# Two tap additions of the third unit moved to accumulating transfers, with a new order of loads and of the first units

### Which function is being tuned?

```python
w = np.exp(weight_gen - np.max(weight_gen, axis=-1, keepdims=True))
w = w / (np.sum(w, axis=-1, keepdims=True) + 1e-09)
x_pad = np.concatenate([np.zeros((B, 6, D), np.float32), x], axis=1)
x_unf = x_pad[:, np.arange(S)[:, None] + np.arange(7)[None, :], :].reshape(B, S, 7, 8, 24)
x = np.einsum('bshk,bskhg->bshg', w, x_unf).reshape(B * S, D)
h = x @ w_in
out = (h * (1.0 / (1.0 + np.exp(-h)))) @ w_out
```

### What does the change do?

The two additions of operation 2 for unit 2 (three terms added onto three others, 128 partitions x 1152 elements each) are made by two transfers on GpSimd's queue that add into their destination. The two halves of unit 2 get separate term buffers, the second of them in the space of the loaded `w_in`. The order of much of units 0 and 1 changes too: all four products of unit 2 now stand in unit 0, the remaining four additions in unit 1; unit 1's turn goes from j = 3 to j = 8. The loads of `w_out` come after the first swaps, half on SyncE's queue; ACT rounds `w_out` between its first hidden values instead of before them; the halo loads, the first `w_in` load and the identity are reordered.

```diff
-    FIRST_STEPS = 4 * WIDE
-    FIRST_CONV_AFTER = {1: (2,), 3: (3, 4)}
-    FIRST_TURN, SPLIT_OUT_AFTER, FIRST_SPLIT = 3, 7, 9
-    ROUND_OUT_AFTER, FIRST_ROUND = 11, 12
-
-    NEXT_WIDE = 2
-    WIDE_AT_1 = [1] * 8 + [0] * 8
-    TURN_1, SPLIT_1 = 7, 10
-    SHIFT_1, EXP_1 = 12, 15
+    NEXT_OPS = (0, 0), (0, 1), (1, 0), (1, 1), (0, 3), (0, 4), (1, 3), (1, 4)
+    FIRST_STEPS = 2 * WIDE + len(NEXT_OPS)
+    FIRST_CONV_BEFORE, FIRST_CONV_AFTER = (), {1: (2, 3), 3: (4,)}
+    FIRST_TURN, FIRST_SPLIT = 8, (9, 10)
+    SPLIT_OUT_AFTER = {2: 0, 8: 1}
+    ROUND_OUT_AFTER, FIRST_ROUND = {3: 0, 9: 1}, 11
+
+    FIRST_NEXT_WIDE = {13: 2, 15: 2}
+    WIDE_AT_1 = [0] * 6 + [1, 1, 0, 2] + [0] * 6
+    TURN_1, ROUND_1, SPLIT_1 = 9, 10, (10, 11)
+    SHIFT_1, EXP_1 = 11, 15
...
+        wide_left = w_in_raw[:, :, :].rearrange("p s f -> p (s f)")[:, 0:K * TD // 2].rearrange("p (k d) -> p k d", k=K)
+        next_buffers = wide_left, wide
...
@@ sync @@
             sp.wait_ge(first_high_ready, 2)
             move_rem(sp, x_high[0], LEFT, first_high_rem_moved)
+            load_w_out(sp, 0)
...
@@ gpsimd @@
             nc.gpsimd.memset(identity[:, :], 0.0).then_inc(identity_set, 1)
+            pool.wait_ge(halo_zeroed, 1)
+            for lane in HALO_BY_POOL:
+                load_halo(pool, lane, halo_by_pool)
+            load_w_in(pool, 0, 1)
             pool.wait_ge(identity_set, 1)
...
-            for n in range(OUT_HALVES):
-                load_w_out(n)
...
                 move_rem(pool, x, n, early_low_rem_moved[unit])
+                if unit == 0:
+                    load_w_out(pool, 1)
+                if unit == 1:
+                    for n, taps in enumerate(next_buffers):
+                        pool.wait_ge(conv_steps, 2 * WIDE + 2 * (n + 1))
+                        pool.dma_start(taps[:, 0:3, :], taps[:, 3:6, :], accum_op=ALU.add).then_inc(taps_added[n], 16)
...
@@ scalar @@
             take_low(0)
             take_low(1)
+            round_in(2)
+            round_first_x(X_MAIN)
+            round_first_x(X_REM)
             take_low(2)
-            round_first_x(X_MAIN)
             take_low(3)
-            round_first_x(X_REM)
-            round_in(2)
...
-            round_out(0)
...
             for j in range(CH):
                 first_hidden(j)
-                if j == ROUND_OUT_AFTER:
-                    round_out(1)
+                if j in ROUND_OUT_AFTER:
+                    round_out(ROUND_OUT_AFTER[j])
...
@@ vector @@
                     if j == FIRST_TURN:
                         turn_x(1, RIGHT, 2 * WIDE)
-                    if j == SPLIT_OUT_AFTER:
-                        split_out(1)
-                        split_out_rem(1)
-                    if j == FIRST_SPLIT:
-                        split_x(1, 0, RIGHT)
-                dve.wait_ge(x_loaded[1], 16)
-
-                dve.wait_ge(x_turned_ready, 2 * 2)
-                for op_no in range(NEXT_WIDE):
-                    next_wide(op_no)
+                    if j in SPLIT_OUT_AFTER:
+                        split_out(SPLIT_OUT_AFTER[j])
+                        split_out_rem(SPLIT_OUT_AFTER[j])
+                    if j in FIRST_SPLIT:
+                        split_x_part(1, 0, RIGHT, (X_MAIN, X_REM)[FIRST_SPLIT.index(j)])
+                    if j in FIRST_NEXT_WIDE:
+                        if done == 0:
+                            dve.wait_ge(x_loaded[1], 16)
+                            dve.wait_ge(x_turned_ready, 2 * 2)
+                        for op_no in range(done, done + FIRST_NEXT_WIDE[j]):
+                            next_wide(op_no)
+                        done += FIRST_NEXT_WIDE[j]
 
             def next_wide(no):
-                conv_wide((2 + no // WIDE) * WIDE, 1, COL_HALVES[no // WIDE], no % WIDE)
+                side, op_no = NEXT_OPS[no]
+                needed = {0: (conv_steps, 2 * WIDE), 3: (taps_added[side], 16), 4: (conv_steps, 2 * WIDE + no)}.get(op_no)
...
+                conv_wide(2 * WIDE, 1, COL_HALVES[side], op_no, next_buffers[side], needed)
```

More of the change, by code:

```diff
@@ L97, in conv_mlp_program @@
     CONV_AT_T2 = [2, 2, 1, 0, 1, 2, 1, 1] + [0] * 8
-    assert NCONV == 2 * K - 1 == sum(NEXT_AT) + sum(CONV_AT) and NEXT_WIDE + sum(WIDE_AT_1) == 2 * WIDE
+    assert NCONV == 2 * K - 1 == sum(NEXT_AT) + sum(CONV_AT) and sum(FIRST_NEXT_WIDE.values()) + sum(WIDE_AT_1) == len(NEXT_OPS)
     assert NCONV == sum(CONV_AT_T1) == sum(NEXT_AT_T1) + sum(CONV_AT_T2)
@@ L198, in conv_mlp_program @@
         x_loaded = [sem(f"x_loaded{b}") for b in range(2)]
+        taps_added = [sem(f"taps_added{n}") for n in range(2)]
         w_in_rounded = sem("w_in_rounded")
@@ L235, in conv_mlp_program @@
         HALO = PAD * DQ
-        HALO_BY_SP, HALO_BY_ACT, HALO_BY_POOL = range(1, 4), range(4, 6), range(6, BATCH_L)
+        HALO_BY_SP, HALO_BY_ACT, HALO_BY_POOL = range(1, 3), range(3, 6), range(6, BATCH_L)
         X_FIRST = 16 * (1 + len(HALO_BY_SP))
@@ L253, in out_half, with load_w_out @@
             return w.rearrange("p (r c) d -> p r c d", r=2)[:, :, n * chunks:(n + 1) * chunks, :]
+        def load_w_out(queue, n):
+            for raw, given in ((w_out_raw, w_out_main), (w_out_rem_raw, w_out_rem_cols)):
+                queue.dma_start(out_half(raw, n), out_half(given.rearrange("p (c d) -> p c d", c=CH), n)
+                                ).then_inc(w_out_loaded[n], 16)
         def swap(queue, x, n, moved):
@@ L345, in pair @@
                     n = RIGHT if first and half == 0 else WHOLE
+                    if first:
+                        moves(t, half, n, True)
                     if not last:
-                        sp.wait_ge(conv_steps, (WIDE + 2, 3 * WIDE + 2)[half] if first else muls_done(t))
+                        sp.wait_ge(conv_steps, (WIDE + 2, 2 * WIDE + 4)[half] if first else muls_done(t))
                         load_x(t + 2, half)
@@ L353, in pair @@
                             load_gen(i + 1)
-                    moves(t, half, n, first)
+                    if not first:
+                        moves(t, half, n, False)
                     if not (first and half == 0):
@@ L384, in _ @@
                                     base=0, channel_multiplier=1).then_inc(identity_set, 1)
[L385 to L388, removed]
+            for n in range(1, PIECES):
                 load_w_in(pool, n, 1)
-            for n in range(OUT_HALVES):
-                load_w_out(n)
             for unit in range(EARLY):
@@ L674, in _ @@
             act.dma_start(x_win[0][:, HALO:HALO + TD // 2], x_lanes[:, 0:TD // 2]).then_inc(x_loaded[0], 16)
+            act.wait_ge(cols_set, 2)
+            nc.scalar.activation(warm_exp[:, :], sign_cols[:, :], ACT.Exp)
             act.wait_ge(halo_zeroed, 1)
@@ L679, in _ @@
             act.dma_start(gen[:, first:], gen_lanes[:, first:2 * JH * K]).then_inc(gen_loaded, 16)
-            act.wait_ge(cols_set, 2)
-            nc.scalar.activation(warm_exp[:, :], sign_cols[:, :], ACT.Exp)
             act.wait_ge(zeros_set, 1)
@@ L725, in _ @@
                 first_hidden(j)
-                if j == ROUND_OUT_AFTER:
-                    round_out(1)
+                if j in ROUND_OUT_AFTER:
+                    round_out(ROUND_OUT_AFTER[j])
                 if j == FIRST_ROUND:
                     round_x(1, 0, RIGHT)
-            unit_steps(1, RIGHT, (1, WHOLE), round_at=SPLIT_1, exp=(1, EXP_1))
+            unit_steps(1, RIGHT, (1, WHOLE), round_at=ROUND_1, exp=(1, EXP_1))
             unit_steps(2, WHOLE, (0, WHOLE), round_at=ROUND_X_T1, parts=0)
@@ L799, in by_head, with conv_wide @@
                 return rows.rearrange("p (m g) -> p m g", g=G)
-            def conv_wide(steps_done, half, n, op_no):
+            def conv_wide(steps_done, half, n, op_no, wide=wide, needed=None):
                 a, b = rows_of(n).start, rows_of(n).stop
                 done = slice(a * DQ, b * DQ)
-                if op_no == 0 and steps_done:
+                if op_no == 0 and steps_done and needed is None:
                     dve.wait_ge(conv_steps, steps_done)
@@ L818, in conv_wide @@
                     to, other = ((slice(0, 3), slice(3, 6)), (slice(0, 3, 2), slice(1, 7, 5)))[op_no - 2]
-                    dve.wait_ge(conv_steps, steps_done + op_no)
+                    dve.wait_ge(*(needed or (conv_steps, steps_done + op_no)))
                     nc.vector.tensor_tensor(wide[:, to, :], wide[:, to, :], wide[:, other, :], ALU.add).then_inc(conv_steps, 1)
                 else:
-                    dve.wait_ge(conv_steps, steps_done + op_no)
+                    dve.wait_ge(*(needed or (conv_steps, steps_done + op_no)))
                     nc.vector.tensor_tensor(conv[:, done], wide[:, 0, :], wide[:, 2, :], ALU.add).then_inc(conv_steps, 1)
@@ L873, in split_first_hidden, with split_x_part @@
                                         ).then_inc(g_low_ready, 1)
+            def split_x_part(unit, half, n, slot):
+                dve.wait_ge(x_high_ready, 2 * unit + (slot - 1))
```

(45 more changed lines are left out.)

### What did one profiled run look like?

The page is one execution under the profiler, slowest core; times in us unless marked ns, Lnnn a source line. Parts: engine busy times, 40 slices in busy tenths (PEclk is TensorE's granted clock), DMA queues, the critical chain, the costliest instruction groups (busy, mean ns, idle before and its releaser), DMA issues.

```text
span 1135.3 us, 24997 instructions
## 1 busy us (share of the span) xinstructions
PE 1119.9 (99%) x10066; PEld 930.0 (82%) x10066; DVE 908.9 (80%) x1343; ACT 661.4 (58%) x1254; POOL 17.3 (2%) x36
## 2 busy tenths in 40 slices
PE   6999999999999999999999999999999999999998
PEld 5988888888888888888888888888888888888886
DVE  7989878788787877878878788887878778788753
ACT  5666646564565656556565465645656565565553
POOL 4100000000000000000000000000000000000000
PEclk8999999999999999999999999999999999999999
DMA  6222122212122211222211222121222112221010
GB/s 203 56 54 78 54 65 71 79 45 64 42 71 79 71 42 52 57 79 71 68 45 52 65 71 79 43 67 41 71 79 71 42 52 57 79 71 40 27 52 15
DMA packets 34662, 71.61 MB, mean 63 GB/s; under 512 B 6240, under 2 KB 10192, under 8 KB 34576
## 3 DMA queue, kind: packets, MB, share of 16 engines
q1 hardware_dynamic: 32640, 66.21, 19.9%
q0 software_dynamic: 1344, 3.45, 1.1%
q10 hardware_dynamic: 592, 0.60, 0.2%
HBM read 24.10 MB, written 12.58 MB: 32 GB/s over the span
## 4 chain that ended last, share of the span: by engine, by line
PE 94%; DVE 4%; ACT 1%; DMA 1%; ACTq 0%; SPq 0%; issue 0%
PE h_bank L441 15%; PE h_bank L418 15%; PE h_bank L420 15%; PE out_a L455 10%; PE out_a L459 10%; PE out_b L468 10%; PE out_b L470 10%; PE out_a L457 10%; DMA x_high<-x_high 1%; DVE g_low L884 1%; DVE terms L815 1%; DVE terms L845 0%; DVE terms L820 0%; PE h_bank L503 0%; PE h_bank L599 0%; DVE conv L850 0%
## 5 line engine op out<-in xcount | busy, mean ns | idle before, releaser
L634 ACT ACTIVATE g_full<-h_bank 128x512 f32<-128x512 f32 (+1 forms) x512 | 305.3, 596 | 437.3 <-PE h_bank L441 437.3
L884 DVE TENSOR_TENSOR g_low<-g_full,g_high 128x512 fp32r<-128x512 f32 (+1 forms) x512 | 345.4, 676 | 210.0 <-ACT g_high L635 209.9
L635 ACT ACTIVATE g_high<-h_bank 128x512 fp32r<-128x512 f32 (+1 forms) x512 | 306.8, 599 | 0.0
L418 PE MATMUL h_bank<-x_high,w_in_high 64*128 64x512 f32 (+1 forms) x1536 | 296.2, 383 | 0.6 <-DMA x_high<-x_high 0.6
L420 PE MATMUL h_bank<-x_high,w_in_low 64*128 64x512 f32 (+1 forms) x1536 | 296.1, 383 | 0.0
L441 PE MATMUL h_bank<-x_low,w_in_high 64*128 64x512 f32 (+1 forms) x1536 | 213.7, 383 | 0.0
L455 PE MATMUL out_a<-g_high,w_out_high 64*128 64x512 f32 (+1 forms) x1056 | 203.0, 381 | 1.3 <-DVE sum_a L890 0.8
L459 PE MATMUL out_a<-g_low,w_out_high 64*128 64x512 f32 (+1 forms) x1056 | 202.5, 380 | 0.0
L457 PE MATMUL out_a<-g_high,w_out_low 64*128 64x512 f32 (+1 forms) x1056 | 202.5, 380 | 0.0
L468 PE MATMUL out_b<-g_high,w_out_rem 64*128 64x512 f32 (+1 forms) x1056 | 202.2, 380 | 0.0
L470 PE MATMUL out_b<-g_low,w_out_rem 64*128 64x512 f32 (+1 forms) x1056 | 202.2, 380 | 0.0
(11 more groups left out here) (101 smaller groups left out, 495.2 us busy)
## 6 DMA issues: line engine op xcount, KB each, us to landing
x_win<-in_x_lanes SPq DMA_DIRECT2D x31, 528.0 KB, 3.7
x_high<-x_high SPq DMA_DIRECT2D x124, 128.0 KB, 2.9
x_low<-x_low SPq DMA_DIRECT2D x120, 128.0 KB, 3.0
out_lanes<-rows_out SPq DMA_DIRECT2D x31, 384.0 KB, 2.3
gen<-in_gen_lanes SPq DMA_DIRECT2D x15, 224.0 KB, 3.7
w_out_raw<-in_w_out_main POOLq DMA_DIRECT2D x2, 512.0 KB, 6.2
w_in_raw<-in_w_in_main POOLq DMA_DIRECT2D x8, 64.0 KB, 3.3
w_out_rem_raw<-in_w_out_rem POOLq DMA_DIRECT2D x2, 256.0 KB, 8.0
```

Source lines behind the costliest of these rows:

```text
L418: nc.tensor.matmul(h[r], w_in_high[rows, slot, cols], xh[rows, x_slot, n], start=slot == 0, stop=False)
L634: nc.scalar.activation(g_full[:, c % G_RING, n], h, ACT.Silu)
L635: nc.scalar.activation(g_high[:, c % G_RING, n], h, ACT.Silu).then_inc(g_high_ready, 1)
L884: nc.vector.tensor_tensor(g_low[:, s, n], g_full[:, s, n], g_high[:, s, n].bitcast(F32), ALU.subtract).then_inc(g_low_ready, 1)
```

### How fast was the old version?

| what | value |
|---|---|
| median of three runs | 1136.09 us (1134.25 to 1136.09) |
| the profiled execution's own time, and its span | 1137.36 us, 1135.3 us |
| busy PE, DVE, ACT, POOL (GpSimd) | 1119.9, 908.9, 661.4, 17.3 us |
| PE busy from 15 to 20 us, granted clock | 2.36 of 5 us, 0.94 |
| PE busy from 20 to 25 us, granted clock | 4.45 of 5 us, 0.50 |
| PE busy from 25 to 30 us, granted clock | 5.00 of 5 us, 0.88 |
| first swap of x_high: in the chain from, for | 13.68 us, 6.82 us |
| share of the transfer engines from 10 to 15 us, 15 to 20 us | 0.96, 0.79 |

### Faster or slower?

Run time stayed within half a per cent, up by 0.17%.

The changed kernel took 1137.52 us (median of 20 runs, 1136.03 to 1139.4), the kernel before 1135.95 us (20 runs): a ratio of 1.0017, with a 95% interval of 1.0011 to 1.0023. It is slower by 1.6 us, where about 3.3 us less was forecast.

A forecast was written before the change was run, and what follows sets the result against it. TensorE was taken to bound the kernel, with only its stops in the first 82 us to win back: 3.5 us won, 1.4 lost, some 1.2 saved, about 3.3 us, giving 1132.8 us (range 1127.5 to 1137.0).

The forecast's parts named there:

- small waits: TensorE's small waits: some 1.2 us saved.
- The start: First swap of x_high: landing some 3 us earlier, its 3.2 us wait nearly gone, clock falling less; worth 3 to 6 us.
- The loss at the rounding and splitting of w_out: Between ScalarE's and VectorE's first hidden values: delays TensorE's output sums, leaving 3.5 us of gain at unit 1's start.
- Unit 1: From unit 1's start to unit 2's swap: TensorE stays 3.5 us ahead, with no loss counted between.
- The accumulating transfers: Two 576 KB adding transfers: 5 to 7 us for one, about 10 us for both, second ending at about 50 us.
- The turn at 49 us: VectorE, without 2.7 us of additions, reaches unit 2's turn at about 49 us, not 52.09; transfers hold it until 51.
- Unit 2's swap: TensorE waits about 2 us for unit 2's swap where it waited 0.6 us: 1.4 us lost.
- The way to be slower that was named: Accumulating transfers take twice the estimate, turn slips to 58 us or so, TensorE waits 8 us or more; about 1140 us.

### Why was the prediction wrong?

The main cause of the outcome is the order of two window loads. The change moved SyncE's 528 KB loads for the third and fourth tile, with a 224 KB load of gen beside the first, from ahead of the moves of x_high (the rounded part of x) to behind them, so that they run just when GpSimd's queue moves x_low (the remainder), which TensorE needs next. With those loads put ahead again and nothing else, the changed kernel took 1133.67 us, 3.9 us less, and 0.18% under the kernel before (interval of the ratio 0.9973 to 0.9991). With them put behind in the kernel before, that kernel took 1140.53 us, 4.6 us more. The prediction summed 3.5 us won at the start of unit 1, 1.4 us lost at unit 2 and 1.2 us saved in small waits; it had no term for these loads.

How the transfers slow each other shows in the view of the tile x_low, cut to the moves of one unit: minimum, median and maximum of their landing times. Unit 1's moves (four of 64 KB), in the kernel before, 35 to 41 us:

```profile
DMA to landing us min/median/max: 1.9/2.1/2.4
```

The same in the changed kernel, 32 to 40 us:

```profile
DMA to landing us min/median/max: 2.3/4.6/4.8
```

And in the changed kernel with the loads ahead, 31 to 37 us:

```profile
DMA to landing us min/median/max: 2.1/2.3/2.7
```

At unit 2 (four of 128 KB) the slowest one, on which TensorE waits in the changed kernel, took 5.3 us before, 6.6 us in the changed kernel and 4.8 us with the loads ahead.

The bytes of x_low are the same and the queues are different, SyncE's for the window and GpSimd's for x_low, and still one is delayed by the other. The Trainium skill, page "DMA: Bandwidth & Descriptors", section "Issuing engines are not separate DMA queues", says that transfers started by ScalarE, SyncE or GpSimd run on the same 16 engines and interleave. The trace agrees: the median landing of unit 1's x_low goes from 2.1 to 4.6 us with the loads of a window and of gen beside it, and back to 2.3 us without. Which of these two loads delays it more, no run separates; at unit 2 the window load stands alone.

Point by point:

- **The start was right.** The first swap was to land some 3 us earlier with w_out loaded behind it, with less of a fall of the clock, worth 3 to 6 us at that point. TensorE's first swapped product came 3.26 us earlier and its first output sum 4.49 us earlier, and the granted clock was 1.00 from 20 to 25 us where it had been 0.50.
- **What the start was worth was read from an execution whose clock fell far.** The execution that showed the clock at 0.50 took 1137.36 us, against a median of 1135.95 us. Of 42 runs of the kernel before that were timed beside the experiments, the 29 with a mean granted clock under 0.999 took 1136.3 us in the mean, the other 13 took 1134.6 us. So part of the lead against this profile is not there to win in every run; where the clock fell in runs without a trace is not shown. With the loads put ahead again the kernel gained 2.3 us by the medians and 3.8 us by the two profiles, where 3.3 us were forecast.
- **The loss at the rounding and splitting of w_out was right.** 3.5 us were to be left at the start of unit 1; it was 3.22 us between the two profiles. TensorE waited 1.1 us for w_out_low and 0.6 us for g_high.
- **Unit 1 was the step that failed.** The sum carried the 3.5 us through unit 1 and priced nothing there. TensorE waited 1.6 us for unit 1's x_low, then ran at a granted clock of 0.66 from 40 to 45 us, and 3.22 us of lead were 0.41 us at the start of unit 2; with the loads put ahead again the lead was 3.30 us and then 4.03 us. The loads' new place was in the change, and the prediction did not ask what would then be in flight beside x_low.
- **The accumulating transfers were sized well and their effect was wrong.** 5 to 7 us were estimated for one; 5.5 and 5.6 us were measured. But the prediction put the end of the second at about 50 us and let it hold the turn, VectorE's transposing of unit 2, until 51 us. The pair took 9.2 us, near the 10 us estimated, but began at 37.29 us and so ended at about 46.5 us, and VectorE never waited for either.
- **The turn at 49 us came at 51.98 us, for another reason.** Taking 2.7 us of additions from VectorE was to bring it forward. VectorE waited 2.6 and 1.4 us for ScalarE's hidden values ahead of the turn, as TensorE was late. With the loads ahead the turn began at 48.36 us with the additions as transfers and at 48.63 us with them on VectorE: the 2.7 us of additions were worth 0.27 us there, about 0.6 us counted from VectorE's last products ahead of them.
- **Unit 2's swap was half of it.** About 2 us of wait for the swap were expected; TensorE waited 1.3 us for x_high and then 1.4 us for x_low, which no step had. The small waits that were to save 1.2 us did not go: the one for sum_a stayed at 0.8 us.
- **The way to be slower that was named did not happen.** It had the accumulating transfers take twice the estimate. The slower time came from transfers that were there before, at another moment.

What stays open: whether the accumulating transfers help or hurt with the loads behind. With the loads ahead they were 1.1 us better than additions on VectorE (1133.67 and 1134.81 us, timed in the same rounds, and only one of eleven runs reaches into the other kernel's). With the loads behind they were 0.9 us worse (1137.52 and 1136.63 us, not timed in the same rounds, with intervals that overlap). Why the clock fell at unit 1 in the changed kernel's profile and not in three others with waits for x_low at the same place is open too. In nine of its 20 runs the mean clock was under 0.999; with the additions back on VectorE it was so in two of 11, with the fourth tile's load alone put ahead in one of 11.

### What carries over to other kernels?

When a change moves an issue within one queue, list for every moment what is then in flight on all queues, and which of it the bounding engine waits for next: here two 528 KB loads, which VectorE first read some 35 us after their issue, and a 224 KB load with them cost 3.9 us by running beside moves of 64 and 128 KB that TensorE needed at once. A bulk load goes where the engines are idle or where nothing urgent is in flight, even if it is ready to go later. And work taken off an engine is not worth its whole duration where that engine waits anyway (here 2.7 us of additions moved the next step by about 0.6 us): mark the same instruction in both timelines and follow the lead from mark to mark until the end.

### What did the runs show of the hardware?

- A transfer inside SBUF that adds 576 KB onto its destination landed 5.5 and 5.6 us after its issue, and 5.8, 6.3 and 7.6 us in kernels that issue a window load while the pair is under way; a 528 KB load from device memory has a median of 3.6 us.
- The granted clock does not follow the waits in a simple way. After waits of 1.0 and 0.6 us the changed kernel showed 0.66 from 40 to 45 us; after a single wait of 1.6 us at the same place, with the fourth tile's load ahead, it showed 1.00. The nine of the changed kernel's 20 runs with a mean clock under 0.999 had a mean span of 1136.4 us, the other eleven 1134.7 us.
- Bulk loads of another queue doubled small moves inside SBUF: beside a 528 KB and a 224 KB load the 64 KB moves of x_low took 4.6 us at the median in the changed kernel, and 2.1 us in the kernel before. In the kernel before itself, with these loads put behind, they took 4.0 us.
